# First 19 gates in their h banks, block 1's convolutions in the accumulators, and a new order of tiles 0 to 30

## What was changed

The gate of tiles 0 to 18 is written over h in its own bank (tile 19 on: in r1), and that bank comes free after the low half of the gate instead of after the gate. Relu of tiles 0 to 15 uses four buffers instead of two. The convolutions of block 1 go to the accumulators of layer 2, and its low half of x_a is taken by VectorE instead of GpSimd. The first products have a new order, and each waits only for its own half of the weights. There are 28 instead of 24 warm-up products, all of 128 rows. The plans of START, BEGIN and RAMP are reordered, out1 lags in START by 1 instead of 2, and weight chunks are converted at a pace of 1.4 instead of 1.6 steps.

```diff
@@ -29,6 +29,7 @@
 
 
 EARLY = IN2 + 1
+IN_BANK = IN2 - 1
 
 
 SPARE = 240
@@ -43,34 +44,36 @@
 
 START = {
     "sync": [("load_a", AHEAD, 0), ("load_b", PAIR_AHEAD, 9, 0), ("load_w", -4)],
-    "tensor": [("in1", -2), ("out1", 2)],
-    "scalar": [("relu1", -1), ("root_step", 8), ("w_out_hi", 2), ("root_square", 7), ("root_first", 6),
-             ("root_end", 8), ("g1hi", 1), ("registers", 8), ("w_in_hi", 2), ("root_guess", 5), ("root_begin", 4),
-             ("root_rest", 7), ("conv_a_first", AHEAD, -4)],
-    "vector": [("monic_side", 5), ("monic_safe", 6), ("monic_inverse", 7), ("monic_c2", 8), ("gate1", 0), ("monic_ratio", 9),
-             ("monic_c01", 10), ("monic_scale", 11), ("conv_b1", AHEAD, (2, 2, 2, 3, 5, 6, 7), 1), ("g1lo", 1),
-             ("conv_a", AHEAD, (0, 3, 5, 7, 8, 10))],
+    "tensor": [("in1", -2), ("out1", 1)],
+    "scalar": [("g1hi", 1), ("relu1", -1), ("root_step", 8), ("w_out_hi", 2), ("root_square", 7),
+               ("root_first", 6), ("w_in_hi", 2), ("root_end", 8), ("registers", 8), ("root_guess", 5),
+               ("root_begin", 4), ("conv_a_first", AHEAD, 1), ("root_rest", 7)],
+    "vector": [("monic_safe", 6), ("monic_inverse", 7), ("monic_c2", 8), ("monic_ratio", 9),
+               ("monic_side", 5), ("monic_c01", 10), ("monic_scale", 11), ("gate1", 0),
+               ("conv_b1", AHEAD, (2, 2, 3, 4, 5, 6, 7), 1), ("g1lo", 1),
+               ("conv_a", AHEAD, (2, 3, 5, 7, 8, 10))],
     "gpsimd": [("w_in_lo", 2), ("w_out_lo", 1)],
 }
 BEGIN = {
-    "sync": [("load_a", AHEAD, 0), ("load_b", PAIR_AHEAD, 9, 0), ("load_w", -4)],
+    "sync": [("load_a", AHEAD, -1), ("load_w", -4), ("load_b", PAIR_AHEAD, 6, 0)],
     "tensor": [("in1", 0), ("out1", 3)],
-    "scalar": [("y1a_out", SUM1, 1), ("cs_b_hi", AHEAD, -4, 1), ("relu1", 0), ("w_in_hi", 2),
-             ("conv_b_first", PAIR_AHEAD, 14, 0), ("w_out_hi", 1), ("registers", 17), ("x2b_hi", SUM1, 0),
-             ("root_end", -1), ("x2a_hi", SUM1, 1), ("g1hi", 1), ("cs_a_hi", AHEAD, 6)],
-    "vector": [("cs_b_lo", AHEAD, -12, 1), ("conv_b_head", PAIR_AHEAD, (14, 17, 17), 0), ("gate1", 0),
-             ("x2b_res", SUM1, 0), ("g1lo", 1), ("x2b_lo", SUM1, 0), ("conv_a", AHEAD, (6, 4, 4, 16, 4, 5))],
-    "gpsimd": [("cs_a_lo", AHEAD, 6), ("w_in_lo", 2), ("w_out_lo", 1)],
+    "scalar": [("y1a_out", SUM1, 1), ("cs_b_hi", AHEAD, -4, 1), ("conv_b_first", PAIR_AHEAD, 14, 0),
+               ("relu1", 0), ("w_in_hi", 2), ("registers", 17), ("w_out_hi", 1), ("x2b_hi", SUM1, 0),
+               ("root_end", -1), ("x2a_hi", SUM1, 1), ("g1hi", 1), ("cs_a_hi", AHEAD, 6)],
+    "vector": [("cs_b_lo", AHEAD, -12, 1), ("gate1", 0), ("conv_b_head", PAIR_AHEAD, (14, 17, 17), 0),
+               ("x2b_res", SUM1, 0), ("x2b_lo", SUM1, 0), ("g1lo", 1), ("cs_a_lo", AHEAD, 6),
+               ("conv_a", AHEAD, (6, 4, 4, 16, 4, 5))],
+    "gpsimd": [("w_in_lo", 2), ("w_out_lo", 1)],
 }
 RAMP = {
-    "sync": [("load_a", AHEAD, 0), ("load_b", PAIR_AHEAD, 0, 0), ("store_y", SUM2, 1), ("load_w", -4)],
+    "sync": [("load_b", PAIR_AHEAD, 0, 0), ("load_a", AHEAD, 4), ("store_y", SUM2, 1), ("load_w", -4)],
     "tensor": [("in1", 0), ("in2", 0), ("out1", 2), ("out2", 4)],
-    "scalar": [("conv_a_first", AHEAD, -1), ("w_in_hi", -4), ("relu1", 0), ("rec2", 1), ("sq2", 0), ("abs2", 0),
-             ("g2hi", 2), ("g1hi", 0), ("rsq2", 0), ("w_out_hi", -2), ("cs_a_hi", AHEAD, 7)],
+    "scalar": [("conv_a_first", AHEAD, -1), ("w_in_hi", -4), ("relu1", 0), ("rec2", 1), ("sq2", 0),
+               ("abs2", 0), ("g2hi", 2), ("g1hi", 0), ("rsq2", 0), ("w_out_hi", -2), ("cs_a_hi", AHEAD, 7)],
     "vector": [("num2", 1), ("conv_a", AHEAD, (-1, 4, 4, 5, 7, 8)), ("conv_b_tail", AHEAD, (9, 11, 13), 0),
-             ("g1lo", 2), ("num1", 1), ("g_neg", 2), ("gate1", 0), ("newton", 1), ("g_first", 1)],
-    "gpsimd": [("x2a_lo", SUM1, 2), ("den_sum", 0), ("w_in_lo", -10), ("w_out_lo", 7), ("g1lo", 0),
-             ("cs_a_lo", AHEAD, 13), ("g2lo", 2)],
+               ("g1lo", 2), ("num1", 1), ("g_neg", 2), ("gate1", 0), ("newton", 1), ("g_first", 1)],
+    "gpsimd": [("x2a_lo", SUM1, 2), ("den_sum", 0), ("w_out_lo", 7), ("g1lo", 0), ("cs_a_lo", AHEAD, 13),
+               ("g2lo", 2), ("w_in_lo", -10)],
 }
 MIDDLE = {
     "sync": [("load_a", AHEAD, 0), ("load_b", PAIR_AHEAD, 0, 0), ("store_y", SUM2, 1)],
@@ -109,9 +112,11 @@
 }
 
 
-W_PACE = 1.6
+W_PACE = 1.4
 START_END, RAMP_END, END_AT = 12, 30, 258
-WARM = 24
+WARM = 28
+DEEP_START = 16
+FIRST_PASSES = ((0, 0), (1, 0), (0, 1), (1, 1), (2, 0), (3, 0), (0, 2), (1, 2), (2, 1), (3, 1))
 
 
 FULL = (2, 3, 5, 6, 8, 9, 11, 12, 14)
@@ -164,7 +169,7 @@
     def take(layer, tile, own):
         bank_free[layer, tile] = user.get(own, ())
         if layer == 0:
-            user[own] = (("gate1", tile + 1),)
+            user[own] = (("g1lo" if tile < IN_BANK else "gate1", tile + 1),)
         elif tile < SPARE:
             user[own] = (("g_done", tile + 1),)
         else:
@@ -348,6 +353,10 @@
 
             if t < NF and t % WCHUNK == 0:
                 eng.wait_ge(S[side], l * n_chunks + t // WCHUNK + 1)
+
+        def first_pass_weights(eng, t, i):
+
+            eng.wait_ge(S["w_in_done" if i in (1, 4) else "wi_hi"], t // WCHUNK + 1)
 
         def in_product(eng, l, t, psum, split, part=range(5)):
 
@@ -390,14 +399,15 @@
             if t < H_BANKS:
 
                 if t == 0:
-                    for parts in (range(2), range(2, 3)):
-                        for tile in range(WCHUNK):
-                            first_block_weights(eng, 0, tile, "w_in_done")
-                            in_product(eng, 0, tile, h1_of(tile), split, parts)
-                    first_block_weights(eng, 0, WCHUNK, "w_in_done")
-                    in_product(eng, 0, WCHUNK, h1_of(WCHUNK), split, range(2))
-                rest = range(3 if t < WCHUNK else 2 if t == WCHUNK else 0, 5)
-                in_product(eng, 0, t, h1_of(t), split, rest).then_inc(S["h1_done"], 1)
+                    for tile, i in FIRST_PASSES:
+                        first_pass_weights(eng, tile, i)
+                        in_product(eng, 0, tile, h1_of(tile), split, range(i, i + 1))
+                early = [i for tile, i in FIRST_PASSES if tile == t]
+                for i in range(5):
+                    if i not in early:
+                        first_pass_weights(eng, t, i)
+                        mm = in_product(eng, 0, t, h1_of(t), split, range(i, i + 1))
+                mm.then_inc(S["h1_done"], 1)
                 return
             first_block_weights(eng, 0, t, "w_in_done")
             wait_bank(eng, 0, t)
@@ -425,7 +435,8 @@
         def pe_out2(eng, t):
             first_block_weights(eng, 1, t, "w_out_done")
             if t == 0:
-                eng.wait_ge(S["g1lo"], EARLY)
+                eng.wait_ge(S["cs_a_lo"], 2)
+                eng.wait_ge(S["cs_b_lo"], 2)
             if t in full:
                 eng.wait_ge(d_w_full, 16 * len(full))
                 wait_g(eng, t)
@@ -463,25 +474,30 @@
 
         def gated(t):
 
-            return [ya_acc[1], yb_acc[1]][t % 2] if t < EARLY else r1[t % 2]
+            return h1_of(t) if t < IN_BANK else r1[t % 2][:, :]
+
+        def relu_of(t):
+
+            return (r1 + rsq)[t % 4][:, :] if t < DEEP_START else r1[t % 2][:, :]
 
         def relu1(eng, t):
             eng.wait_ge(S["h1_done"], t + 1)
-            after(eng, S["gate1" if t < EARLY else "g1lo"], t - 1)
-            eng.activation(r1[t % 2][:, :], h1_of(t), ACT.Relu, bias=0.5,
+            if t < DEEP_START:
+                after(eng, S["gate1"], t - 3)
+            else:
+                after(eng, S["gate1" if t < IN_BANK + 2 else "g1lo"], t - 1)
+            eng.activation(relu_of(t), h1_of(t), ACT.Relu, bias=0.5,
                            scale=1.0 / 6.0).then_inc(S["relu1"], 1)
 
         def gate1(eng, t):
             eng.wait_ge(S["relu1"], t + 1)
-            if t < EARLY:
-                after(eng, S["g1lo"], t - 1)
-            eng.scalar_tensor_tensor(out=gated(t)[:, :], in0=r1[t % 2][:, :], scalar=1.0,
+            eng.scalar_tensor_tensor(out=gated(t), in0=relu_of(t), scalar=1.0,
                                      in1=h1_of(t), op0=ALU.min, op1=ALU.mult).then_inc(S["gate1"], 1)
 
         def g1hi(eng, t):
             eng.wait_ge(S["gate1"], t + 1)
             after(eng, S["n1_done"], t - 1)
-            round_hi(eng, g1_hi[t % 2][:, :], gated(t)[:, :]).then_inc(S["g1hi"], 1)
+            round_hi(eng, g1_hi[t % 2][:, :], gated(t)).then_inc(S["g1hi"], 1)
 
         def g1lo(eng, t):
             if (t < EARLY) != (eng is nc.vector):
@@ -489,7 +505,7 @@
             if t >= EARLY:
                 eng.wait_ge(S["g1lo"], t)
             eng.wait_ge(S["g1hi"], t + 1)
-            eng.tensor_tensor(g1_lo[t % 2][:, :], gated(t)[:, :],
+            eng.tensor_tensor(g1_lo[t % 2][:, :], gated(t),
                               f32(g1_hi[t % 2][:, :]), ALU.subtract).then_inc(S["g1lo"], 1)
 
 
```

(15 more changed lines are left out.)

## The computation

```python
w = softmax(weight)                                  # 8 heads x 7 taps
x = einsum('hk,bskhg->bshg', w, unfold(x_padded))    # 8192 tokens, 192 features
h = x @ w_in;  g = h * clip(h + 3, 0, 6) / 6;  x = g @ w_out         # d_ff 2048
h = x @ w_in;  P = a0 + a1*h + a2*h**2 + a3*h**3                     # d_ff 2048
Q = 1 + |b0|*|h| + |b1|*h**2;  out = (P / (Q + 1e-6)) @ w_out
```

## Where the time went without the edit

| | |
|---|---|
| time, median of 3 (range) | 1201.67 us (1201.63 to 1202.23) |
| span of the profiled execution | 1201.9 us |
| TensorE (PE) busy | 1186.5 us, 99% |
| VectorE (DVE) busy | 1160.7 us, 97% |
| ScalarE (ACT) busy | 1065.5 us, 89% |
| GpSimd (POOL) busy | 1072.9 us, 89% |
| granted TensorE clock | 1.00 over the span, but 0.83 from 10 to 20 us |

### Profiler output for the unedited kernel

One profiled execution on the slowest core, in us unless ns is written; L12 is line 12 of the kernel. 1 busy time (PEld: TensorE's weight loads), 2 busy tenths in 40 slices (PEclk: granted clock), 3 DMA queues, 4 the chain that ended last, 5 costly groups with the idle time before them and its releaser, 6 DMA issues. The chain is left out here.

```text
span 1201.9 us, 17842 instructions
## 1 busy us (share of the span) xinstructions
PE 1186.5 (99%) x5145; PEld 963.2 (80%) x5145; DVE 1160.7 (97%) x1784; ACT 1065.5 (89%) x1980; POOL 1072.9 (89%) x829
## 2 busy tenths in 40 slices
PE   8999999999999999999999999999999999999998
PEld 6778888888888888888888888888888888888754
DVE  7999999999999999999999999999999999998898
ACT  7888899898998988989998899889999899888886
POOL 5989989898998989999898998999989899898874
PEclk9999999999999999999999999999999999999999
DMA  4400000000000000010000000000000000000010
GB/s 147 152 2 10 1 23 1 23 10 23 1 1 24 9 23 1 1 32 1 22 1 15 17 2 23 1 23 10 1 23 1 23 1 1 14 1 14 1 44 13
DMA packets 11313, 22.02 MB, mean 18 GB/s; under 512 B 1744, under 2 KB 3152, under 8 KB 11216
## 3 DMA queue, kind: packets, MB, share of 16 engines
q1 hardware_dynamic: 10928, 20.89, 5.9%
q10 hardware_dynamic: 288, 0.01, 0.0%
HBM read 14.60 MB, written 6.29 MB: 17 GB/s over the span
## 5 line engine op out<-in xcount | busy, mean ns | idle before, releaser
L525 POOL TENSOR_TENSOR den<-den,sqr 128x512 f32<-128x512 f32 x246 | 360.7, 1466 | 92.3 <-ACT den L499 91.1
L599 POOL TENSOR_TENSOR g_lo<-g,g_hi 128x512 fp32r<-128x512 f32 x246 | 319.4, 1298 | 7.9 <-ACT g_hi L605 7.9
L492 POOL TENSOR_TENSOR g_lo<-r,g_hi 128x512 fp32r<-128x512 f32 x235 | 309.9, 1319 | 1.7 <-ACT g_hi L605 1.3
L605 ACT ACTIVATE g_hi<-g 128x512 fp32r<-128x512 f32 x246 | 155.9, 634 | 54.9 <-PE y1b_acc L385 47.1
L529 ACT ACTIVATE rsq<-den 128x512 f32<-128x512 f32 x246 | 155.0, 630 | 45.6 <-POOL den L525 42.7
L519 DVE SCALAR_TENSOR_TENSOR num<-h,monic,num 128x512 f32<-128x512 f32 x246 | 184.6, 751 | 8.2
L513 DVE SCALAR_TENSOR_TENSOR num<-h,monic,sqr 128x512 f32<-128x512 f32 x246 | 183.2, 745 | 0.0
L552 DVE SCALAR_TENSOR_TENSOR h<-num,monic,h 128x512 f32<-128x512 f32 x238 | 178.3, 749 | 0.2
L478 DVE SCALAR_TENSOR_TENSOR r<-r,h 128x512 f32<-128x512 f32 x235 | 160.4, 683 | 14.2 <-ACT r L471 13.4
L545 DVE SCALAR_TENSOR_TENSOR den<-den,h 128x512 f32<-128x512 f32 x238 | 161.9, 680 | 1.0 <-ACT h L541 0.9
L574 DVE SCALAR_TENSOR_TENSOR g<-den,h 128x512 f32<-128x512 f32 x238 | 161.1, 677 | 0.2
(11 more groups left out here) (182 smaller groups left out, 2886.8 us busy)
## 6 DMA issues: line engine op xcount, KB each, us to landing
stage_w<-w_pack SPq DMA_DIRECT2D x16, 448.0 KB, 3.4
raw_a<-x_a SPq DMA_DIRECT2D x16, 259.0 KB, 3.2
out<-y_a SPq DMA_DIRECT2D x16, 256.0 KB, 2.0
out<-y_b SPq DMA_DIRECT2D x16, 128.0 KB, 2.3
raw_b<-x_b SPq DMA_DIRECT2D x14, 129.5 KB, 2.7
r<-w_pack SPq DMA_DIRECT2D x4, 96.0 KB, 2.0
raw_b<-x_b SPq DMA_DIRECT2D x4, 65.5 KB, 4.6
y_a<-w_pack SPq DMA_DIRECT2D x2, 96.0 KB, 2.3
```

Source lines behind the costliest of these rows:

```text
L492: eng.tensor_tensor(g1_lo[t % 2][:, :], gated(t)[:, :], f32(g1_hi[t % 2][:, :]), ALU.subtract).then_inc(S["g1lo"], 1)
L525: eng.tensor_tensor(den_of(t), den_of(t), sqr_of(t), ALU.add).then_inc(S["den_sum"], 1)
L599: eng.tensor_tensor(g2_lo[t % 2][:, :], g2[t % 2][:, :], f32(g2_hi[t % 2][:, :]), ALU.subtract).then_inc(S["g2lo"], 1)
L605: return eng.activation(dst, src, ACT.Copy)
```

## A guess before measuring

The prediction took TensorE to bound the first 80 us and summed 0.5 + 0.9 + 1.2 - 0.3 + 0.2 = 2.5 us of gain, giving 1199.2 us, range 1196.5 to 1202.2 us.

## Measured

The edit hardly moved the run time (+0.22%).

| | before | changed |
|---|---|---|
| time, median of 13 runs each | 1202.20 us | 1204.94 us |
| range of the runs | 1201.63 to 1203.61 us | 1204.27 to 1205.34 us |
| span of the profiled execution | 1201.9 us | 1202.3 us |

The ratio after over before is 1.0022, with a 95% interval of 1.0014 to 1.0029. The change costs 2.7 us; 1199.2 us, with a range of 1196.5 to 1202.2 us, was forecast.

The account below looks back on a forecast made before the run.

Parts of the forecast that it names:

- TensorE was held to bound the first 80 us: First 80 us: TensorE, almost never idle, sets the time, so early gains or losses reach the end nearly whole.
- The half clock at 12 to 16 us: From about 12.3 to 15.9 us: lowered clock costs 1.8 us; four more full warm-up products win half, 0.9 us.
- More products before the low half of x: At 11.2 to 12.0 us: two more products run before the low half, start 0.15 us sooner; 0.5 us won.
- spread taps: Before 22.83 us: VectorE's two taps delay the gate's low half; spreading them, with more relu buffers, wins 1.2 of 1.7 us.
- four relu buffers: Tiles 0 to 15: more relu buffers, together with taps spread out, win 1.2 of 1.7 us of missing starts.
- 0.3 us for the chain: Early tiles: VectorE takes on 0.75 us, out1 one tile sooner can wait on relu, gate, high, low; 0.3 us lost.
- The forecast wait: Early tiles: out1, one tile sooner, can wait on relu, gate, high, low (2.6 us of instructions); within 0.3 us taken back.
- Freed GpSimd time: Later in the kernel: GpSimd time set free by the change gives 0.2 us.
- The rival: Early tiles: TensorE waits on the chain while clock falls; 1.5 us lost, 0.5 won, 1202.7 us; no separate chance given.
- The count of 276 products: From 10.15 to 80 us: windows count 276 products, taking 62.7 us at full-clock spacing of 0.227 us.
- the 7.1 us of loss: From 10.15 to 80 us: about 7.1 us lost beyond the 62.7 us the products take at full clock.

## Afterwards

### Why the prediction was wrong

The kernel got slower by 2.7 us (1202.2 to 1204.9 us) where 2.5 us of gain were forecast, and the main cause is in none of the forecast's terms. When a convolution tap of VectorE, which reads two tensors in SBUF, meets GpSimd's low half of the gate, which reads two as well, one of the two takes its usual time and the other is held up (0.74 and 1.89 us, or 1.85 and 1.30 us). At two meetings near 71 and 77 us, where the two start within 15 ns of each other, GpSimd used to wait; after the change VectorE waits. Each tap takes 1.85 instead of 0.74 us, and since VectorE is 99.5% busy there (60 to 80 us) and TensorE waits for its gate, nearly all of it reaches the end. The proof goes both ways: with a 0.1 us memset on GpSimd ahead of each of those two instructions the changed kernel takes 1202.2 us, and with a 0.14 us operation on VectorE ahead of the two taps the kernel before takes 1204.3 us. These runs put 2.0 to 2.1 us on the two lost handovers (meetings in which the tap is the one that waits): 1204.3 - 1202.2 = 2.1 us in the old kernel, 2.0 us in the spans of the changed one. Without them the changed kernel takes as long as the old one, 1202.2 us, so of the forecast gain nothing is left even then: its part that came at the start was lost again before 70 us.

Point by point:

- TensorE was held to bound the first 80 us, "so time won or lost early reaches the end nearly whole". This is the step that failed first. It holds from 85 us on: the distance between two versions stays within 0.1 us from there to 160 us. It also holds for time lost to the half clock: 1.9 us at 43 us and still 1.9 us at 71 us. It does not hold for the time won by the change: with the two handovers won the changed kernel is 1.1 us ahead of the old one at in product 14 (40.66 against 41.76 us), 0.1 us ahead at in products 17 and 20 (48.66 against 48.72, 57.14 against 57.21 us) and 0.3 us behind at in product 23 (69.71 against 69.45 us). Between 40 and 70 us TensorE is idle for 2.3 us in the changed kernel's profile and for 1.4 us in the old kernel's at full clock, in waits for VectorE and for ScalarE's copy of the first accumulator. VectorE is 99% busy from 60 to 80 us, and its taps take 0.74 to 1.85 us depending on how they meet GpSimd; no term of the sum had that.
- The half clock at 12 to 16 us, 0.9 us of hoped-for gain: mis-sized, it should have been nothing. It belonged to the one execution that was profiled. The kernel before with the two short VectorE operations, which has the same start, shows 1.00 there, and with the old warm-up put back the changed kernel takes 1204.45 us, no more than with the new one. The forecast took a rare execution for the usual one. Of 55 further executions of the kernel before, 47 have spans of 1199.3 to 1200.7 us and only 8 have 1201.7 to 1202.0 us (six of these at a mean clock of 0.998, two at 1.00; what slowed those two isn't shown). The profile gave a hint: its span of 1201.9 us lay as high as the times themselves, while in every later run the time is 1.8 to 2.2 us above the span.
- More products before the low half of x, spread taps, four relu buffers, less 0.3 us for the chain: 1.4 us were forecast and 1.1 to 1.2 us came, at 40 us. How they split among the edits was not isolated; the sooner start is not among them, as the first product starts at 10.25 us, against 10.15 and 10.05 us in the two traces of the old kernel's start. The forecast wait did turn up (1.01 us idle before the first out product at 16.45 us; GpSimd's low half of the out weights and VectorE's low half of the gate ended within 0.03 us of each other, at 16.33 and 16.30 us), but the old kernel at full clock waits twice there, 0.86 and 0.61 us. The lead was nearly gone at 48 us: a first tap of 1.81 us at 44.8 us cost 0.7 us of it, and with that tap freed (0.75 us, TensorE 0.70 us earlier at 48 us) the next one took 1.91 us and the kernel still took 1202.4 us.
- Freed GpSimd time, 0.2 us: nothing of it is seen. GpSimd is idle longer at 60 to 80 us (12.4 instead of 15.2 us busy), but from 17 to 100 us TensorE waits for GpSimd in neither kernel's profile; at 71 to 77 us it was the moment at which GpSimd reads SBUF that counted.
- The rival, that early tiles wait on the chain while the clock falls: its time, 1202.7 us, lay on the right side, but only by chance. Its mechanism isn't what happened: at 20 to 40 us TensorE has no idle time, and from 10 to 100 us its clock is 1.00.
- The count of 276 products from 10.15 to 80 us, and the 7.1 us of loss worked out from it: the count adds up windows, and a product that crosses an edge counts in both. 269 products start there, which by the same working puts the loss at 8.8 us. The sum doesn't use it.

What could have been seen beforehand: in the old trace itself, up to 80 us, taps of one shape take 0.73 to 1.18 us (512 columns), and a b tap of 256 columns takes 1.38 us at 20.8 us, where 0.47 us is its undisturbed time, while GpSimd's low half of the weights runs. The lines of the kernel before, the last one an undisturbed tap of that shape:

```profile
20.43 1.46 POOL L613 TENSOR_TENSOR win_lo<-stage_w,win_hi 128x512 fp32r<-128x512 f32 x1
20.79 1.38 DVE L724 SCALAR_TENSOR_TENSOR conv_b<-raw_b,tap,conv_b 128x256 f32<-128x256 f32 x1
...
29.65 0.47 DVE L724 SCALAR_TENSOR_TENSOR conv_b<-raw_b,tap,conv_b 128x256 f32<-128x256 f32 x1
```

The forecast counted the two taps there, 1.98 us, as plain work; about 1.0 us of it was waiting. The Trainium skill, page "SBUF — State Buffer", section "Who interferes with whom", states that a VectorE instruction with two SBUF inputs contends with a GpSimd instruction that reads SBUF, and that what they contend for is an exclusive lock. The traces agree: 1.85 us is the tap's 0.74 us and most of GpSimd's 1.30 us, and the other way round 1.89 us is GpSimd's 1.30 us and most of the tap's 0.74 us. The same section of the Trainium skill states that a VectorE instruction with at most one SBUF input, outside the 2-port perf modes, doesn't contend with GpSimd. Here too the traces agree: block 1's taps, which the change moved to the accumulators in PSUM, take 741 to 748 ns (512 columns) and 476 to 491 ns (256 columns) in all cases, also under GpSimd's conversions. That is a true advantage of the change for these taps; block 2's taps, left in SBUF, met GpSimd as before.

What stays open: the medians differ by 2.7 us, of which the two handovers themselves explain 2.0 to 2.1 us. Of the 13 runs of the changed kernel those with a mean clock of 1.00 took 1204.3 to 1204.6 us, and most others 1204.9 to 1205.3 us; with the old warm-up put back TensorE's clock drops to 0.57 at 75 to 79 us, just behind the first lost handover, where it had made only 6 products in 3 us, and from there on this execution is 0.5 us behind the changed kernel's profile (in product 26 at 85.93 against 85.43 us, in product 24 at 75.15 against 75.16 us). With the handovers won and nothing else changed all ten runs lay within 1202.1 to 1202.4 us; with the wait at 44.8 us added two of 11 took 1203.5 and 1204.1 us. That the rest, some 0.6 us, is this clock is likely, but no profile of a changed kernel's run of 1204.9 us or more shows it, and the 0.5 us between the medians with the new and the old warm-up (1204.94 and 1204.45 us) were not followed up. It is also open which edit of the many moved the meetings by the few nanoseconds that decided them, and where the changed kernel loses the 0.3 us between in products 20 and 23.

### What to carry to other kernels

Where VectorE is the engine that others wait for, list its instructions with two SBUF inputs and look at what GpSimd runs beside them: here the same shape with two durations (0.74 and 1.85 us) was a lost handover, and each one cost 1.1 us of VectorE's time. A reordering of a tuned start should be judged by those meetings in the stretch that follows, and not only by the waits that it removes; putting the accumulating operand in PSUM took block 1's taps out of the contest (741 to 748 ns also beside GpSimd). Before a stretch of half clock in a single profile is counted as a loss that can be won back, check that the profiled span fits the usual times (here 1201.9 us, where most executions have spans near 1200.0 us).

### What the runs showed of the hardware

- A meeting within 15 ns goes either way, and the starts in the record don't tell which: tap 71.39 and GpSimd 71.40 us (tap waits), tap 73.09 and GpSimd 73.10 us (GpSimd waits).
- A VectorE instruction that is on record first can still lose. With GpSimd's conversion held back behind the tap at 44.8 us, the next tap is on record from 50.53 us and GpSimd's instruction from 50.61 us, with GpSimd's previous one ending at about 50.64 us; GpSimd's went first all the same and the tap took 1.91 us. Where the previous GpSimd instruction had 0.3 us left, the tap went next instead: in the kernel before, from 63.93 us it took 0.88 us, and GpSimd's next took 1.76 us. In the changed kernel it did so with 0.15 us left too (51.15 us, 0.75 us), so where the line runs is not shown.
- The drop of TensorE's clock isn't confined to the start: 0.57 over 75 to 79 us, with 10 products in 4 us where the changed kernel's own profile has 17, after 3 us in which TensorE was busy for 1.3 us. This is the execution with the old warm-up. The same wait in the changed kernel's own profile left the clock at 1.00.
